# An RWKV attention and two mixture-of-experts layers: the product of r and k on GpSimd

## What was changed

The product gets a loop of its own in GpSimd's program, behind the constants, with the semaphore `rk_ready`. It waits for the load of r and k, and, for its own output buffer (from the third group on), for the `small_columns` that read it. `qk_ready` now counts two steps a group, K and Q.

```diff
+        rk_ready = sem("rk_ready")
...
-                    sp.wait_ge(qk_ready, 3 * g + 3)
+                    sp.wait_ge(qk_ready, 2 * g + 2)
+                    sp.wait_ge(rk_ready, g + 1)
                     load_rk(g + 2)
...
+            def natural(z):
+
+                return z[:].rearrange("d c (f i) -> d f c i", f=2)
+
+            for g in range(NG):
+                pool.wait_ge(rk_loaded[g % 2], 16 * (g // 2) + 16)
+                if g >= 2:
+                    pool.wait_ge(small_filled, g)
+                r, k = (rkt[g % 2][:, z, :].rearrange("d (f c i) -> d f c i", f=2, c=CH) for z in range(2))
+                nc.gpsimd.tensor_tensor(natural(rk[g % 2]), r, k, ALU.mult).then_inc(rk_ready, 1)
...
-                pe.wait_ge(qk_ready, 3 * g + 1)
+                pe.wait_ge(qk_ready, 2 * g + 1)
...
-                pe.wait_ge(qk_ready, 3 * g + 2)
+                pe.wait_ge(qk_ready, 2 * g + 2)
...
-                    pe.wait_ge(qk_ready, 3 * g)
+                    pe.wait_ge(rk_ready, g)
...
-                    dve.wait_ge(qk_ready, 3 * (g - 1) + 2)
+                    dve.wait_ge(qk_ready, 2 * (g - 1) + 2)
...
-            def products(g):
-
-                nc.vector.tensor_tensor(natural(rk[g % 2]),
-                                        rkt[g % 2][:, 0, :].rearrange("d (f c i) -> d f c i", f=2, c=CH),
-                                        rkt[g % 2][:, 1, :].rearrange("d (f c i) -> d f c i", f=2, c=CH), ALU.mult
-                                        ).then_inc(qk_ready, 1)
...
-            products(0)
...
                 outputs(g, 0)
-                if more:
-                    products(g + 1)
                 outputs(g, 1)
```

## What the kernel has to compute

```python
def _attn_ref(r, k, v, w, u):            # (B, H, S, D) = (2, 8, 768, 48)
    for t in range(S):
        kt, vt, rt, wt = (k[:, :, t], v[:, :, t], r[:, :, t], w[:, :, t])
        cur = np.einsum('bhd,bhe->bhde', u[None] * kt, vt)
        y[:, :, t] = np.einsum('bhd,bhde->bhe', rt, state + cur)
        state = wt[:, :, :, None] * state + np.einsum('bhd,bhe->bhde', kt, vt)
    return y

def reference(**kwargs):
    attn_out = _attn_ref(**attn_kwargs)
    x = attn_out.transpose(0, 2, 1, 3).reshape(B * S, H * D)
    x = _moe_ref(x=x, **moe_kwargs)       # 8 experts, 384 -> 1024 -> 384, top 1
    return _moe2_ref(x=x, **moe2_kwargs)  # the same with a capacity
```

## Baseline

| | |
|---|---|
| Median of 3 runs | 475.29 us (475.04 to 481.58) |
| The profiled execution's own time | 473.0 us |
| Span of its trace | 471.2 us |
| VectorE busy | 381.5 us (81% of the span) |
| TensorE busy | 429.1 us (91%) |
| GpSimd busy | 112.3 us (24%) |
| 48 to 60 us: TensorE, VectorE, ScalarE, GpSimd busy | 11.37, 11.43, 4.67, 0.00 us |
| 48 to 60 us: granted TensorE clock, DMA busy share | 1.00, 0.85 |
| The product on VectorE (L901) | 8 times 0.950 us, first at 9.9, last at 92.9 us |

### Profiler output for the unedited kernel

How to read it: one execution, slowest core, us unless ns; L and a number is a source line. 1 busy time by engine, 2 the same in 40 slices (tenths; PEclk the granted TensorE clock), 3 DMA queues, 4 the chain that set the end, 5 groups by cost and what they waited for, 6 DMA issues and landing times.

```text
span 471.2 us, 8913 instructions
## 1 busy us (share of the span) xinstructions
PE 429.1 (91%) x2755; PEld 374.4 (79%) x2755; DVE 381.5 (81%) x612; ACT 307.5 (65%) x516; POOL 112.3 (24%) x87
## 2 busy tenths in 40 slices
PE   7999998977599999999999955699999999999991
PEld 3988888874389999998898952488898889988891
DVE  7899999958678888888888816588989989899870
ACT  1333333330588888888888720579899998999970
POOL 4000000000212233322222220133343434334330
PEclk9999999997899999999999986999999999999997
DMA  8589898608261002677310005578676786301000
GB/s 305 138 288 321 310 322 306 217 24 294 86 233 34 34 22 87 236 277 226 130 34 30 17 32 148 175 257 279 202 288 223 250 283 224 110 28 34 28 17 4
DMA packets 38692, 77.20 MB, mean 164 GB/s; under 512 B 6885, under 2 KB 26431, under 8 KB 38673
## 3 DMA queue, kind: packets, MB, share of 16 engines
q1 hardware_dynamic: 33024, 67.36, 42.1%
q0 software_dynamic: 4096, 9.55, 6.0%
q10 hardware_dynamic: 1552, 0.05, 0.2%
HBM read 71.80 MB, written 8.31 MB: 170 GB/s over the span
## 4 chain that ended last, share of the span: by engine, by line
PE 72%; DMA 11%; DVE 9%; issue 4%; ACT 1%; SPq 1%; DVEq 0%; ACTq 0%; POOL 0%; POOLq 0%
PE bank L796 18%; PE bank L769 17%; PE bank L781 9%; PE bank L803 9%; PE bank L756 5%; PE bank L682 3%; PE bank L676 3%; DMA xrow<-x_rows,gidx 2%; PE bank L734 2%; DMA wt<-in_w_dram 2%; PE bank L748 2%; DMA x_rows<-yrow,sidx 2%; DVE A L910 2%; DMA w2s<-in_moe_w_dram 1%; DMA w1s<-in_moe_w_dram 1%
## 5 line engine op out<-in xcount | busy, mean ns | idle before, releaser
L1118 DVE TENSOR_TENSOR w_parts<-w1s,w_parts 128x1536 fp32r<-128x1536 f32 x60 | 105.1, 1755 | 11.9 <-ACT w_parts L523 11.3
L1126 DVE TENSOR_TENSOR w_parts<-w2s,w_parts 128x768 fp32r<-128x768 f32 x120 | 106.8, 951 | 0.4 <-ACT w_parts L530 0.4
L796 PE MATMUL bank<-w_parts,hT_hi 128*128 128x384 f32 x480 | 103.6, 347 | 0.0
L397 POOL DMA_INDIRECT xrow<-x_rows,gidx x34 | 55.9, 1643 | 195.1 <-DVE gidx L1108 132.8
L523 ACT ACTIVATE w_parts<-w1s 128x1536 fp32r x60 | 88.8, 1484 | 20.7 <-SPq L323 11.8
L769 PE MATMUL bank<-w_parts,xT_hi 128*128 128x512 f32 x360 | 95.2, 401 | 1.3 <-ACT xT_hi L537 1.3
L530 ACT ACTIVATE w_parts<-w2s 128x768 fp32r x120 | 94.1, 835 | 0.0
L796 PEld LDWEIGHTS bank<-w_parts,hT_hi 128*128 128x128 f32 x480 | 81.1, 188 | 2.6 <-issue 2.2
L769 PEld LDWEIGHTS bank<-w_parts,xT_hi 128*128 128x128 f32 x360 | 68.5, 192 | 14.9 <-issue 0.9
L781 PE MATMUL bank<-w_parts,xT_lo 128*128 128x512 f32 x180 | 55.6, 417 | 0.0
L1161 DVE TENSOR_TENSOR hT_lo<-bank,hT_hi 128x512 fp32r<-128x512 f32 x60 | 41.5, 692 | 17.2 <-ACT hT_hi L563 16.8
(11 more groups left out here) (139 smaller groups left out, 492.7 us busy)
## 6 DMA issues: line engine op xcount, KB each, us to landing
w1s<-in_moe_w_dram SPq DMA_DIRECT2D x16, 1536.0 KB, 6.9
w2s<-in_moe_w_dram SPq DMA_DIRECT2D x16, 1536.0 KB, 7.1
rkt<-in_rk_dram SPq DMA_DIRECT2D x8, 768.0 KB, 10.4
wt<-in_w_dram SPq DMA_DIRECT2D x8, 390.5 KB, 8.4
vt<-in_v_dram SPq DMA_DIRECT2D x8, 336.0 KB, 4.1
vT<-in_vT_dram SPq DMA_DIRECT2D x8, 288.0 KB, 10.7
x_rows<-out_pair SPq DMA_DIRECT2D x4, 576.0 KB, 4.4
xrow<-x_rows,gidx POOLq DMA_INDIRECT x34, 4.2
```

The costliest lines, as they stand in the source:

```text
L397: pool.indirect_dma_start(xrow[:, 0:wide], None, src[:, :], bass.IndirectOffsetOnAxis(ap=gidx[:, 0:1], axis=0), bounds_check=bound, oob_is ...
L796: nc.tensor.matmul(y_ps[:, 0:DM], hT[HI][:, q, :], w2c[:, z, q, :], start=(q == 0 and z == HI), stop=False)
L1118: nc.vector.tensor_tensor(w1c[:, LO, :, cols], w1s[:, bass.ds(s, 1), :, cols].rearrange("p a k n -> p (a k) n"), w1c[:, HI, :, cols].bitca ...
L1126: nc.vector.tensor_tensor(w2c[:, LO, ks, :].rearrange("p k n -> p (k n)"), w2s[:, bass.ds(s, 1), ks, :].rearrange("p a k n -> p (a k n)"), ...
```

## On the chip

The kernel now needs 2.1% more time.

The changed kernel takes 485.95 us (median of 10 runs, 479.94 to 487.50), the kernel before 475.17 us (10 runs, 472.04 to 481.58). The ratio is 1.0207, with a 95% interval of 1.0164 to 1.0249: slower by about 2%. That the kernel got slower is clear of the noise; on which side of 2% the loss lies is not.

The account below looks back on a forecast made before the run. The prediction took the attention's path to be the chain through TensorE and VectorE's scans, with the product off it. 475.3 us plus 2.4 us of contention gave 477.7, stated as 477.0 us, range 473.8 to 482.5.

Parts of the forecast that it names:

- The sum: Whole kernel: 475.3 us before, plus 2.4 us of contention in the attention, less nothing, gives 477.7 us.
- No gain from the freed VectorE: Attention: removing 0.95 us a group, 7.6 us in all, only lengthens VectorE's idle time from 0.50 to 1.45 us.
- The mechanism of the loss in the attention: Attention: r and k land between first and second scans; two-SBUF-input scans may be held up, 0 to 1 us a group.
- the term that failed: Attention: scans held up beside GpSimd's product, taken as 0.3 us in each of eight groups, +2.4 us.
- GpSimd's time for the product: Attention, GpSimd: two inputs and 768 elements take two to three times a 0.65 us write, 1.5 to 2.2 us.
- No trace of before shows that contention: Attention: the caveat that the assumed hold-up of scans beside GpSimd, +2.4 us, was seen in no earlier trace.

## Afterwards

### Why the prediction was wrong

Forecast were 477.0 us, slower by 0.4%, and a range of 473.8 to 482.5; measured were 485.95 us for 475.17. The direction was right, the size was not. (The sum itself gave 477.7 us; the 477.0 is a rounding that its numbers don't support, and it changes nothing here.)

- **No gain from the freed VectorE: right.** The product stood where VectorE had to wait for TensorE anyway. With the product gone, the wait before the second half of the outputs grew from 0.50 to 1.32 us (forecast 1.45) and the scan behind it came no earlier. With the product on GpSimd at a harmless moment, and the later loads of weights made small, the kernel took 473.81 us; with it on VectorE and the same loads, on another chip, 474.18 us.
- **The mechanism of the loss in the attention: named rightly.** The forecast was that scans of two SBUF inputs may be held up beside GpSimd's product, because r and k land among the scans. With the same product run once more on GpSimd, and VectorE's own left in place, the trace had scans of up to 2.58 us and an attention of 83.8 us for 79.5 (the kernel took 487.03 for 476.38 us, part of it in the expert layer). Memsets of 1.78 us, started by the same loads, left every scan under 1 us. With the product held until K and Q were made no scan behind the start-up was long, and the kernel took 478.78 us beside 476.38.
- **Its size: the term that failed.** The sum took 0.3 us a group out of a possible 0 to 1 us, 2.4 us in all. Measured were 6.2 us, 0.8 us a group: with the loads of weights from the fifth expert on cut to 32 KB, which leaves no loss in the expert part, the kernel took 474.18 us without the change and 480.42 us with it. Behind the first group single meetings lengthened a scan or the small product of the decays by 0.4 to 1.6 us, and the groups behind them took up to 2.9 us more than 11.5, so the upper end of 1 us was wrong too. What the sum had no term for is the second step: a scan lengthened from 0.94 to 2.52 us left TensorE waiting 2.21 us (0.63 before the change) for VectorE's scans of the states, its granted clock was then 0.56 for 3 us, twelve of its matmuls stood in the chain with 2.29 instead of 1.32 us, and that group took 14.2 us. In the profiled run the attention lost 3.4 us, most of it in that group; in the profiled run of the pair with small loads it lost 7.0.
- **The expert part: no term at all.** The forecast passed the attention's delay on one to one. With 6.2 us in place of 2.4 the sum would give 481.5 us, inside the stated range; it is the rest that took the result out of it. The profiled run lost another 7.3 us in the first expert layer, where a scatter's issue ended 0.75 us behind the issue of a load of weights and the scatter landed after 8.2 us, for 2.5 us before the change and 4.8 us for a scatter with an equally long issue and no load close to it. With the later loads cut to 32 KB no step between scatters was long, and the difference between changed and unchanged kernel fell from 10.8 to 6.2 us. The 4.6 us between them go with the large loads; they are a difference of medians of sets of runs, and no closer than that.
- **GpSimd's time for the product: right.** The estimate was 1.5 to 2.2 us; it took 1.82 us alone and 1.96 us on the mean. The Trainium skill, "GPSIMD Engine Reference", section "3.1 Elementwise — side-by-side cycle accounting", gives 1.96 times VectorE's time for a larger addition of two tensors; here it is 1.82 to 0.95 us, 1.9 times.
- **"No trace of before shows that contention": true of scans, but a near kin was there.** In the trace of the kernel before, GpSimd's scatters took 2.40 us to issue when VectorE's subtraction of two SBUF inputs had begun 0.2 us before them (186.44 and 186.67 us), and 1.00 us when both started together at 197.26. That could have warned that the two engines hold each other up, and by more than a fraction of a microsecond.

The main cause of the measured outcome: GpSimd reads r and k at the moment they land, in the middle of VectorE's scans, which read two SBUF tensors as well, and each waits for the other, with TensorE's lower clock behind the longest of these waits; that is 6.2 of the 10.8 us. Holding the product until K and Q were made took this back: 478.78 us for 485.95 with the large loads, 473.81 for 480.42 with the small ones, 7.2 and 6.6 us.

Open is why the changed kernel so often has scatter and load close together. The event isn't tied to the change: it happened with the product held and with memsets too, and the kernel before ranges over 11 us in some sets of its own runs (471.97 to 482.97 us). A later start alone did not bring it: a delay of 4.7 us behind the attention cost 4.8 us, with steps of 10.99 us. In each of the six traces with large loads a load was issued within 1.2 us of the end of a scatter's issue, so shifts of a few tenths decide. Small loads took nothing off the kernel before (474.18 beside 473.94 us) and some 5 us off the two kernels with the product on GpSimd (480.42 for 485.95, 473.81 for 478.78, measured on different chips), which speaks for a systematic shift; it was not shown.

### What to carry to other kernels

Before work is moved from VectorE to GpSimd, ask two things of the trace: does VectorE wait at that place anyway (then nothing is won), and which instructions of VectorE will run beside the new one (if they read two SBUF tensors and stand on the chain, most of its length can be added to them, here 1.57 of 1.82 us, and more than that to the group). A semaphore that lets GpSimd start as soon as its data has landed leaves the moment to the DMA; one that starts it when VectorE turns to PSUM, here `qk_ready`, the semaphore of K and Q, cost nothing measurable. And a kernel that leaves two transfers racing within about 1 us of each other has a time that small changes can move by several us, so look for such pairs before a difference of 1% is explained.

### What the runs showed of the hardware

- GpSimd's multiply of two 128x768 fp32 tensors took 1.82 us alone. A VectorE scan that was next in line ended 0.82 us after it, whatever was left of the product when the scan began (0.6 to 1.8 us). In the other direction the product took 2.57 us when a scan started within 0.03 us of it and kept its own 0.94 to 0.97 us.
- Three GpSimd memsets of 1.78 us together did not touch scans (0.94 to 0.99 us), and a product did not touch VectorE's masks with one PSUM input (1.00 us for two, which is what they take without it).
- The issue of an indirect scatter on GpSimd took 1.00 to 1.02 us when VectorE's 1.75 us subtraction of two SBUF tensors was not running or had begun at most 0.02 us before it, and 1.9 to 2.6 us when that had begun 0.05 us or more before; so it was in each of the nine traces. By itself this cost nothing: with small loads the steps stayed at 10.55 to 10.58 us, but for the first and the last.
- A scatter whose issue ended 0.59 to 1.16 us behind the issue of a 1.5 MB load stretched its step by 2.6 to 4.8 us; at 0.31 us behind it was 0.4 us, and at some 4.3 us behind nothing.
